# Low parts by TensorE and ScalarE, first bonus coefficients by TensorE, more of the weight fold in front

**Trace summary.** The page is one execution under the profiler, slowest core; times in us unless marked ns, Lnnn a source line. Parts: engine busy times, 40 slices in busy tenths (PEclk is TensorE's granted clock), DMA queues, the critical chain, the costliest instruction groups (busy, mean ns, idle before and its releaser), DMA issues.

```text
span 859.8 us, 18794 instructions
## 1 busy us (share of the span) xinstructions
PE 828.9 (96%) x8089; PEld 664.9 (77%) x8089; DVE 499.9 (58%) x651; ACT 338.6 (39%) x658; POOL 110.3 (13%) x86
## 2 busy tenths in 40 slices
PE   3989989999999999999999999999999999999998
PEld 1555767787788778777888888888888888888886
DVE  5999888797887887882354633433433433433332
ACT  3344463552552543633344523333333333323322
POOL 1102313322322323222000000000000000000000
PEclk9999999999999999999999999999999999999999
DMA  8855134142142251302202001001001000000000
GB/s 338 299 145 118 30 88 90 36 114 71 50 118 61 59 118 48 72 27 99 88 1 110 1 1 37 1 1 37 1 0 38 1 1 37 0 0 33 4 0 37
DMA packets 11980, 51.77 MB, mean 60 GB/s; under 512 B 1696, under 2 KB 1824, under 8 KB 10176
## 3 DMA queue, kind: packets, MB, share of 16 engines
q1 hardware_dynamic: 11472, 48.63, 19.4%
q10 hardware_dynamic: 432, 2.03, 0.6%
HBM read 45.94 MB, written 4.72 MB: 59 GB/s over the span
## 4 chain that ended last, share of the span: by engine, by line
PE 75%; DVE 20%; issue 3%; ACT 1%; DMA 1%; DVEq 0%; ACTq 0%
PE bank L874 23%; PE bank L675 15%; PE bank L896 11%; DVE X L480 9%; PE HB L896 8%; PE bank L688 5%; PE PT L896 4%; DVE XR L563 2%; PE HB L298 2%; PE HB L317 2%; DVE T L484 2%; DVE XR L609 1%; DVE ab L715 1%; DVE xl L504 1%; PE PT L351 1%
## 5 line engine op out<-in xcount | busy, mean ns | idle before, releaser
L1076 DVE SCALAR_TENSOR_TENSOR graw<-gt,bank 128x512 f32<-128x512 f32 x95 | 65.3, 688 | 169.3 <-ACT gt L983 169.3
L983 ACT ACTIVATE gt<-bank 128x512 f32<-128x512 f32 x95 | 56.8, 598 | 179.3 <-PE bank L874 179.3
L675 PE MATMUL bank<-xh,w12h 128*128 128x512 f32 x288 | 115.0, 399 | 0.1
L675 PE MATMUL bank<-xh,w12l 128*128 128x512 f32 x288 | 114.9, 399 | 0.0
L675 PE MATMUL bank<-xl,w12h 128*128 128x512 f32 x288 | 113.8, 395 | 0.0
L874 PE MATMUL bank<-zh,wih 128*128 128x512 f32 x288 | 112.0, 389 | 0.0
L874 PE MATMUL bank<-zl,wih 128*128 128x512 f32 x288 | 112.0, 389 | 0.0
L874 PE MATMUL bank<-zh,wil 128*128 128x512 f32 x288 | 112.0, 389 | 0.0
L1078 DVE TENSOR_TENSOR gl<-graw,gh 128x512 fp32r<-128x512 f32 x95 | 65.8, 692 | 66.4 <-ACT gh L987 66.4
L987 ACT ACTIVATE gh<-graw 128x512 fp32r<-128x512 f32 x95 | 60.0, 632 | 72.0 <-DVE graw L1076 72.0
L480 DVE TENSOR_TENSOR X<-X,T 128x1024 f32<-128x1024 f32 x60 | 83.1, 1386 | 2.5
(11 more groups left out here) (123 smaller groups left out, 1491.3 us busy)
## 6 DMA issues: line engine op xcount, KB each, us to landing
nrk<-in_rk SPq DMA_DIRECT2D x11, 768.0 KB, 7.3
X<-in_rkT SPq DMA_DIRECT2D x20, 384.0 KB, 6.8
nv<-in_vp SPq DMA_DIRECT2D x12, 512.0 KB, 4.0
out_y<-osb SPq DMA_DIRECT2D x18, 256.0 KB, 2.1
W<-in_wT SPq DMA_DIRECT2D x22, 192.0 KB, 3.4
w<-in_w3T SPq DMA_DIRECT2D x8, 512.0 KB, 8.1
w12raw<-in_w SPq DMA_DIRECT2D x3, 1024.0 KB, 12.0
wiraw<-in_w_in SPq DMA_DIRECT2D x1, 3072.0 KB, 10.3
```

Of the source, the lines that this page charges most:

```text
L675: last = nc.tensor.matmul((pa if kind == "a" else pb)[:, :], lhs, (xh, xl, xh)[part][par][:, kk, :], start=(i == 0), stop=(i == UP // 2 - 1))
L983: nc.scalar.activation(gt[:], hb[f % 2][:, :], ACT.Relu, bias=3.0).then_inc(act_t, 1)
L1076: nc.vector.scalar_tensor_tensor(graw[:], gt[:], 6.0, hb[f % 2][:, :], ALU.min, ALU.mult).then_inc(dve_g, 1)
```

**Old kernel.**

| what | value |
|---|---|
| median of 3 runs | 862.79 us |
| profiled execution, its own time | 861.91 us |
| its span, granted clock of TensorE | 859.8 us, 0.999 |
| TensorE, VectorE, ScalarE, GpSimd busy in the span | 828.9, 499.9, 338.6, 110.3 us |
| 0 to 12 us: TensorE and VectorE busy | 0.00, 1.69 us |
| 12 to 24 us | 8.49, 11.48 us |
| 24 to 36 us | 11.60, 11.09 us |
| 36 to 48 us | 11.44, 11.17 us |
| 95 to 150 us | 51.82, 47.95 us |
| 150 to 390 us, four stretches of 60 | 58.95, 59.56, 59.59, 59.53; 47.63, 48.86, 51.34, 48.76 us |
| first scores of rounds 0, 1, 2, 3 made by VectorE (L563), start | 21.80, 46.04, 72.55, 108.29 us |
| low parts of x in round 0, VectorE (L504) | 0.42 and 0.55 us |
| copy of the middle state in round 0, VectorE (L517) | 0.69 us |
| loads of rk[0] and of u, on ScalarE's queue ahead of X | 768 and 192 KB |

**Computes.**

```python
for t in range(S):                              # S = 768, state is D x D per head
    cur = einsum('bhd,bhe->bhde', u[None] * kt, vt)          # the bonus term
    y[:, :, t] = einsum('bhd,bhde->bhe', rt, state + cur)
    state = wt[:, :, :, None] * state + einsum('bhd,bhe->bhde', kt, vt)
x = y as (3072 tokens) x 384
h = (x @ w1) * (x @ w2) @ w3                    # 384 -> 1024 -> 1024
x = h @ w_out                                   # 1024 -> 384
h = x @ w_in                                    # 384 -> 2048
out = (h * clip(h + 3, 0, 6) / 6) @ w_out2      # 2048 -> 384
```

**Change tried.** The first bonus coefficients no longer come from rows of r and k: VectorE multiplies X's r and k planes into Dg, TensorE multiplies that by columns of u (8 small products) behind the first scores, and ScalarE copies the result; rk[0] is no longer loaded, and rk[1] is loaded without a wait, u for GpSimd later and on another queue. The low parts of the folded weights, and those of x in rounds 0 to 3, are made by adding minus the high part into the bank on TensorE (a product with minus identity) and a copy by ScalarE, in place of a subtraction by VectorE. In rounds 0 and 1 ScalarE copies the middle state. 12 instead of 8 fold products stand before round 0 and 25 instead of 24 behind each of rounds 0 and 1, so that 2 instead of 8 are left for round 2. w_out is loaded in 4 pieces instead of 2. The shares of the first feed-forward layer by slot are new in all rounds from 3 on. The guards on the products of 8 decays (`block_products`) move from slot 7 to slot 5 from round 3 on, and `pair_products` from slot 5 to slot 4 in rounds 0 and 1.

```diff
-FOLD_EARLY = 8
-FOLD_BEHIND = (4, 3, 2, 2, 2, 1, 2, 4, 4)
-FOLD_LATE = FOLD_EARLY + NG * sum(FOLD_BEHIND)
-
-FF1_WEIGHT = (2.9, 3.4, 3.1, 3.3, 2.3, 1.4, 0.8, 3.0, 4.6)
+FOLD_EARLY = 12
+FOLD_BEHIND = ((4, 3, 2, 2, 2, 2, 2, 4, 4), (4, 4, 3, 2, 2, 2, 2, 4, 2))
+FOLD_LATE = FOLD_EARLY + sum(sum(x) for x in FOLD_BEHIND)
+
+FF1_WEIGHT = (2.9, 3.4, 3.1, 3.3, 2.3, 2.6, 0.8, 2.6, 3.8)
+FF1_FIRST = (2.9, 3.4, 3.1, 3.3, 2.3, 1.4, 0.8, 3.0, 4.6)
...
 def behind(n, slot):
     if n < NG:
-        low = FOLD_EARLY + n * sum(FOLD_BEHIND) + sum(FOLD_BEHIND[:slot])
-        return FOLD[low:low + FOLD_BEHIND[slot]]
+        low = FOLD_EARLY + sum(sum(x) for x in FOLD_BEHIND[:n]) + sum(FOLD_BEHIND[n][:slot])
+        return FOLD[low:low + FOLD_BEHIND[n][slot]]
...
     cost = [3 if x[0] == "fold" else 1 for x in work]
-    low, high = ((n % NG + sum(FF1_WEIGHT[:x]) / sum(FF1_WEIGHT)) / NG * sum(cost) for x in (slot, slot + 1))
+    weight = FF1_WEIGHT if n > NG else FF1_FIRST
+    low, high = ((n % NG + sum(weight[:x]) / sum(weight)) / NG * sum(cost) for x in (slot, slot + 1))
...
     def load_rk(e, n):
-        if n:
-            e.wait_ge(dve_coef, n)
+        if n > 1:
+            e.wait_ge(dve_coef, n - 1)
...
+    def pe_x_rest(pe, n, g, par):
+
+        for bb, bank_ in ((0, PT[:, :]), (1, HB[:, 0, :])):
+            b = GB * g + bb
+            if n == 0 and bb == 0:
+                pe.wait_ge(act_neg, 1)
+            pe.wait_ge(act_x, 2 * n + bb + 1)
+            nc.tensor.matmul(bank_[:, 0:DM], neg[:], xh[par][:, :, b * T:(b + 1) * T], start=False, stop=True,
+                             skip_group_check=True).then_inc(pe_xl, 1)
...
         if slot == 0:
...
             pe_blocks(pe)
+            if n == 0:
+                pe_first_coef(pe)
...
         elif slot == 5:
-            pe.wait_ge(dve_mid, n + 1)
+            pe.wait_ge(*((act_mid, n + 1) if n < NG else (dve_mid, n + 1 - NG)))
...
         elif slot == 6:
...
             pe_y(pe, n, g, 1)
+        elif slot == 8 and n < EARLY:
+            pe_x_rest(pe, n, g, n // NG % 2)
...
+    def pe_first_coef(pe):
+
+        pe.wait_ge(dve_rk, 1)
+        pe.wait_ge(ud_in, 16)
+        for q in range(Q):
+            last = nc.tensor.matmul(pb[:, 0:2 * Q].rearrange("t (o q) -> t q o", q=Q)[:, q, :],
+                                    Dg[:, 2 * q:2 * q + 2, :].rearrange("p a t -> p (a t)"), ud[:, q % PAIRS, :],
+                                    start=True, stop=True)
+        last.then_inc(pe_coef, 1)
+
+    def act_first_coef(act):
+
+        act.wait_ge(pe_coef, 1)
+        nc.scalar.activation(coef[:], pb[:, 0:2 * Q], ACT.Copy).then_inc(act_coef, 1)
...
     def diagonals(act, n, o):
...
             act.wait_ge(setup_pool, 1)
-        act.wait_ge(dve_coef, n + 1)
         if n:
+            act.wait_ge(dve_coef, n)
             act.wait_ge(pe_S, n)
+        else:
+            act.wait_ge(act_coef, 1)
...
+        def x_rest(bb, bank_):
+            b = GB * g + bb
+            act.wait_ge(pe_xl, 2 * n + bb + 1)
+            nc.scalar.activation(xl[par][:, :, b * T:(b + 1) * T],
+                                 bank_[:, 0:DM].rearrange("p (k t) -> p k t", k=KD), ACT.Copy).then_inc(act_xl, 1)
...
         if slot == 0:
...
             nc.scalar.activation(AS[:], HB[:].rearrange("s o (q t) -> s (o q) t", t=HALF), ACT.Copy).then_inc(act_A, 1)
+            if n == 0:
+                act_first_coef(act)
         elif slot == 1:
             copies(act, n, 2)
-            if n:
-                diagonals(act, n, 0)
+            diagonals(act, n, 0)
         elif slot == 2:
-            if n:
-                diagonals(act, n, 1)
+            diagonals(act, n, 1)
...
                                      ACT.Copy).then_inc(act_K, 1)
+        elif slot == 4 and n < NG:
+            act.wait_ge(pe_S, n + 1)
+            nc.scalar.activation(mid[:].rearrange("p q c -> p (q c)"), HB[:, 0, :], ACT.Copy).then_inc(act_mid, 1)
...
         elif slot == 8 and n + 1 < ROUNDS:
+            if n < EARLY:
+                x_rest(0, PT)
+                x_rest(1, HB[:, 0])
...
         def middle_state():
             e.wait_ge(pe_S, n + 1)
-            if n < NG:
-                nc.vector.tensor_copy(mid[:], halves(0)).then_inc(dve_mid, 1)
-            else:
-                e.wait_ge(pool_dec, n + 1 - NG)
-                nc.vector.tensor_tensor(mid[:], halves(0), dec[:], ALU.add).then_inc(dve_mid, 1)
+            e.wait_ge(pool_dec, n + 1 - NG)
+            nc.vector.tensor_tensor(mid[:], halves(0), dec[:], ALU.add).then_inc(dve_mid, 1)
             if n < KEPT:
-                e.wait_ge(dve_mid, n + 1)
+                e.wait_ge(dve_mid, n + 1 - NG)
...
+
+        def left_of_first_state():
+            e.wait_ge(act_mid, n + 1)
+            ln.inc(nc.vector.tensor_tensor(dec[:], mid[:], by_block(1), ALU.mult))
...
         def first_updates(m):
-            e.wait_ge(x_in[m % 2], 16 + 32 * (m // 2))
+            e.wait_ge(*((x_in[m % 2], 16 + 32 * (m // 2)) if m else (dve_rk, 1)))
...
         def bonus(m):
-            if m:
-                e.wait_ge(pool_ruk, m)
-                e.wait_ge(act_dg, 2 * m)
+            e.wait_ge(pool_ruk, m)
+            e.wait_ge(act_dg, 2 * m)
...
-        def first_bonus_terms():
-            e.wait_ge(u_in, 16)
-            e.wait_ge(rk_in, 16)
-            ruk = nrk[:, 0]
-            ln.inc(nc.vector.tensor_tensor(ruk, ruk, ub[:].unsqueeze(2).to_broadcast([P, 2, GB, PAIRS * D]), ALU.mult))
-            ln.wait()
-            ruk = ruk.rearrange("t o b c -> t (o b c)")
-            ln.inc(nc.vector.tensor_tensor(ruk, nrk[:, 1].rearrange("t o b c -> t (o b c)"), ruk, ALU.mult))
-            ln.wait()
+        def first_products_of_r_and_k():
+            e.wait_ge(x_in[0], 16)
+            nc.vector.tensor_tensor(Dg[:].rearrange("p (q h) t -> p q (h t)", h=2), X[0][:, 0], X[0][:, 1],
+                                    ALU.mult).then_inc(dve_rk, 1)
...
         if slot < 0:
-            first_bonus_terms()
-            bonus(0)
...
             block_products()
+            first_products_of_r_and_k()
...
                 off_zero(n + 1)
+        elif slot == 4 and n < NG:
+            pair_products(n + 1)
         elif slot == 4:
             middle_state()
+        elif slot == 5 and n < NG:
+            left_of_first_state()
         elif slot == 5 and ahead:
             pair_products(n + 1)
+            if n > NG:
+                block_products()
         elif slot == 7:
-            x_lo(0, PT)
-            x_lo(1, HB[:, 0])
+            if n >= EARLY:
+                x_lo(0, PT)
+                x_lo(1, HB[:, 0])
...
                 new_state()
-            if ahead:
+            if ahead and n <= NG:
...
                         if f == 0:
-                            pe.wait_ge(dve_x, B * (m + 1))
+                            pe.wait_ge(*((act_xl, B * (m + 1)) if m < EARLY // NG else (dve_x, B * (m + 1 - EARLY // NG))))
...
-    def wo_load(e, half):
-
-        rows = slice(half * KF // 2, (half + 1) * KF // 2)
-        e.dma_start(wo_sb[:, rows, :], wo[:, rows, :]).then_inc(wo_in[half], 16)
+    def wo_load(e, q):
+
+        rows = slice(2 * q, 2 * q + 2)
+        e.dma_start(wo_sb[:, rows, :], wo[:, rows, :]).then_inc(wo_in[q], 16)
...
             if it >= KD:
-                pe.wait_ge(dve_wf, it - KD + 1)
-        if it == 0 and jt % (KF // 2) == 0:
-            pe.wait_ge(wo_in[jt // (KF // 2)], 16)
+                pe.wait_ge(act_wl, it - KD + 1)
+        if it == 0 and jt % 2 == 0:
+            pe.wait_ge(wo_in[jt // 2], 16)
...
-    def dve_fold(e, it):
-
-        e.wait_ge(act_wf, it + 1)
-        nc.vector.tensor_tensor(wfl[:, it, :], acc[it % KD][:, 0:DM], wfh[:, it, :].bitcast(FP32),
-                                ALU.subtract).then_inc(dve_wf, 1)
+
+    def pe_fold_rest(pe, it):
+
+        if it == 0:
+            pe.wait_ge(act_neg, 1)
+        pe.wait_ge(act_wf, it + 1)
+        nc.tensor.matmul(acc[it % KD][:, 0:DM], neg[:], wfh[:, it, :], start=False, stop=True,
+                         skip_group_check=True).then_inc(pe_wl, 1)
+
+    def act_fold_rest(act, it):
+
+        act.wait_ge(pe_wl, it + 1)
+        nc.scalar.activation(wfl[:, it, :], acc[it % KD][:, 0:DM], ACT.Copy).then_inc(act_wl, 1)
...
     def _(sync):
...
         w3_load(sync, 0)
-        for half in range(2):
-            wo_load(sync, half)
+        for q in range(4):
+            wo_load(sync, q)
...
         w3_load(sync, 2)
+        sync.dma_start(ub[:].rearrange("p o c -> p (o c)"), u.partition_broadcast(P)).then_inc(u_in, 16)
...
                 pe_behind(pe, n, slot)
+                for it in folded(*slot_before(n, slot)):
+                    pe_fold_rest(pe, it)
...
     def _(act):
-        act.dma_start(ub[:].rearrange("p o c -> p (o c)"), u.partition_broadcast(P)).then_inc(u_in, 16)
-        load_rk(act, 0)
         load_x(act, 0)
+        act.dma_start(ud[:].rearrange("p a o -> p (a o)"), uT).then_inc(ud_in, 16)
...
```

(37 more changed lines are left out.)

**Forecast.** From round 2 on TensorE alone was taken to set the pace, so the end moves by its lost idle time less its work gained. Terms -4.5 - 4 + 3.5 = -5 us gave 857.8 us, range 852.5 to 861.8.

**After the run.** The edit hardly moved the run time (-0.29%).

The changed kernel takes 860.65 us (median of 6, 858.64 to 861.76), the one before 863.17 us (median of 6, 862.6 to 863.55): ratio 0.9971, 95% interval 0.996 to 0.9982. It is faster by 2.5 us, half of what was forecast. (The kernel before was run again with each batch of experiments, at 863.17, 862.87 and 863.06 us, and each ratio is to its own batch. A difference between two of the other kernels is one of medians from different batches, so it can be off by up to about 1 us.) Its profiled execution took 861.76 us with a span of 860.0 us and a mean granted clock of 0.996; the four executions at 0.996 took 860.6 to 861.8 us, the two at 1.000 took 858.64 and 860.21 us.

The account below looks back on a forecast made before the run.

Parts of the forecast that it names:

- moving six fold products forward changes no sum: Fold products taken from round 2 and done earlier: claimed to leave TensorE's total unchanged, so no term in the sum.
- The time up to the first scores: Before round 0: first fold product at 9.5 us, first scores at 18.5 us, TensorE's idle time about 4.5 us less.
- VectorE relieved: Rounds 0 and 1: VectorE loses some 3.3 us a round; TensorE's gaps and waits for first scores shrink by 4 us.
- Work added on TensorE: 16 products with minus identity at 0.18 us, 2.9 us, and coefficient products about 0.6 us: 3.5 us added.
- The other side: New hand-overs from ScalarE stall in-order TensorE 0.5 to 1 us at each of twelve places: 865 us; slower 0.06.

**Why the gain was half of the forecast.**

The forecast was 857.8 us, 5 us below the time before; the measured time is 860.65 us, inside the range of 852.5 to 861.8, and faster as forecast. The step that failed is "moving six fold products forward changes no sum", a price of zero. The sum of the work is the same, but in round 2 the fold products were work for which TensorE waited for no other engine in the trace, and they kept the second column block of the feed-forward layer away from the first. Without them TensorE reached that block 2.8 us before ScalarE had copied the first one out and idled; in the profiled execution its granted clock then was 0.68, 0.50 and 0.69 in three stretches of 3 us, 3.4 us lost. With the fold counts of before alone put back the kernel took 857.5 us. With 12 products in front and 8 still left for round 2 it took 856.2 us, 4.4 us less than the change as made: that is the main cause of the missing half.

Point by point:

- **The time up to the first scores, forecast 4.5 us less.** The sum is nearly right, in part by luck. The first fold product started at 10.7 us (forecast 9.5, before 13.7; 9.9 to 10.2 in the profiles of the other kernels with the same loads), the first scores at 21.6 us (forecast 18.5, before 23.1). That is 1.5 us sooner with four more fold products done, worth 4 x 0.67 = 2.7 us: 4.2 us. The forecast took the pace of a running TensorE for the first products; they went at half of it until 16.5 us (see below). The start came 1.2 us late, and the slow products just filled the 1 us of waiting that the forecast had left before the scores, so the two misses nearly cancel in the idle time. No run changed this part alone.
- **VectorE relieved, forecast 4 us of waits less.** Right in kind, too small. With VectorE making the low parts of the folded weights and of x again, and the fold counts of before in both kernels, the time was 4.4 us longer (861.95 against 857.52 us), 3.7 us at equal clock. That is net of the 2.9 us of TensorE's products with minus identity, so it stands for 6.6 us of waits (the copy of the middle state, which the forecast counted too, stayed with ScalarE in both). The profiles agree: TensorE's waits for VectorE's two kinds of scores were 9.9 us in the one and 3.5 us in the other. The forecast counted the waits for the first scores and the gaps of 48 to 95 us, not those for the second scores behind 95 us (2.9 of 5.2 us in the kernel before); and 1.9 of its 3.9 us of waits for the first scores stand in front of round 0 and belonged to the term above. This part carried the gain.
- **The guards on the products of decays two slots earlier and new shares by slot, from round 3 on.** Without them 862.0 us, thus 1.35 us gained; the idle time from 150 to 420 us fell from 2.62 us without them to 1.23 us. The forecast had no term of its own for it.
- **Work added on TensorE, forecast 3.5 us.** The products with minus identity took the forecast 0.18 us, 2.9 us in all. The eight coefficient products took 1.9 us instead of the 0.6 us that the forecast put down without a working, so 4.8 us. A product of 2 columns was not cheap: its two weight loads came 0.12 us apart (below).
- **Six fold products moved, forecast 0.** The failed step: 4.4 us. How many are left for round 2 decides it, not how many stand in front: 12 in front with 8 kept for round 2 was the fastest of all. With 2 left instead of 8, TensorE's slot 1 of round 2 also holds 14 feed-forward products instead of 4, the first of the second column block among them. Whether it would have been enough to hold that block back from the slot was not run.
- **The other side, stalls of 0.5 to 1 us at each of twelve new hand-overs from ScalarE.** There was little of it: 0.8 us at one product with minus identity that waits for the high part (L832), the only wait for a new copy above 0.5 us in the profile. The stall that counted was at an old hand-over.

The measured terms add up to -4.2 - 6.6 - 1.35 + 4.8 + 4.4 = -2.95 us, against 2.5 us gained; they come from profiles and from different pairs of kernels, so they can't close better. Two errors of the forecast had opposite signs. With the relief of VectorE sized right and the moved products still at zero it would have been -4.5 - 6.6 + 3.5 = -7.6 us, further from the 2.5 us of the change as made and near the 6.8 us of the kernel with 8 fold products kept for round 2 (863.06 against 856.22 us in the same comparison).

How the 4.4 us divide between half clock and waits isn't settled. In the profiled execution the half clock is 3.4 us and the longer idle time 2.2 us. Moving only ScalarE's two copies forward in round 2 won 2.6 us (858.1 us) with a full clock, and with the idle time of 70 to 95 us not smaller (3.74 against 3.36 us) but in pieces of at most 1.6 us. But the two executions of the changed kernel whose clock was 1.000 still took 858.64 and 860.21 us, 2.4 and 4.0 us more than 856.22 us, and the four at 0.996 took 860.6 to 861.8 us. So the clock's part differs from execution to execution, and the waits cost something without it.

**What to carry to other kernels.**

Work that depends on nothing is not only so many microseconds: it is what an in-order engine does while the others are not ready. Before moving it to the front, look at what stands behind its old place, and which engine must have finished what by then. Where a program deals its work out to slots by weight, taking some away also shifts all the rest between slots. And a gap can cost more than its length: one of 2.8 us on TensorE was followed by 6.8 us of half clock in one profile (3.4 us lost) and by 3.4 us of it in another (1.7 us lost).

**What the runs showed of the hardware.**

**The clock after a wait.** The granted clock fell from 1.00 to 0.50 in four kernels, each time behind a wait of TensorE:

| the changed kernel, with | wait, and its end | at 0.50 | lost |
|---|---|---|---|
| nothing undone | 2.84 us, 84.9 us | 85.0 to 91.9 us | 3.4 us |
| guards and shares from round 3 on undone | 2.84 us, 83.4 us | 85.1 to 88.5 us | 1.7 us |
| fold counts of before (8 in front) | 1.28 us, 19.2 us | 22.1 to 25.5 us | 1.7 us |
| the same, low parts by VectorE | 2.40 us, 19.2 us | 19.6 to 29.9 us | 5.1 us |

From 12 to 20 us TensorE worked 6.72 us in the third and 5.60 us in the fourth. The clock stayed at 1.00 behind a wait of 1.85 us before the first scores in the kernel before, behind one of 1.4 us in round 2 with 12 in front and 8 left, and with 3.74 us of idle time in pieces of at most 1.6 us where ScalarE's two copies had been moved. So in these rows the length of a wait alone does not tell whether the clock falls, nor for how long. The Trainium skill, "TensorE: Matmul & The Clock Gate", Part 1 (the HAM clock gate), says that the throttled state is the default and activity releases it; the profiles fit it, with 0.50 right behind a wait and 1.00 again after TensorE had worked without a gap.

**The pace at the start.** The first fold products go at half pace. Weight loads (PEld) of TensorE in the kernel before and in the one after:

```profile
17.00 0.34 PEld L762 LDWEIGHTS bank<-wo_sb,w 128*128 128x128 f32 x1 [0.30 <-issue]
17.64 0.34 PEld L762 LDWEIGHTS bank<-wo_sb,w 128*128 128x128 f32 x1 [0.30 <-issue]
18.21 2.45 PEld L762 LDWEIGHTS bank<-wo_sb,w 128*128 128x128 f32 x8 [0.24 <-issue]
```

```profile
15.27 0.34 PEld L816 LDWEIGHTS bank<-wo_sb,w 128*128 128x128 f32 x1 [0.30 <-issue]
15.91 0.34 PEld L816 LDWEIGHTS bank<-wo_sb,w 128*128 128x128 f32 x1 [0.30 <-issue]
16.55 4.50 PEld L816 LDWEIGHTS bank<-wo_sb,w 128*128 128x128 f32 x14 [0.30 <-issue]
```

A record follows the last after 0.64 us, later after 0.31 to 0.33 us, though the column of the granted clock says 1.00 for this stretch. A load of 128x128 took 0.34 us there, as it did in round 2 of the changed kernel at a granted clock of 0.50 (0.33 us), and 0.19 us at 1.00. So the start most likely ran at half clock, unrecorded. The slow part lasted 4.5 us before (13.7 to 18.2) and 5.9 us after (10.7 to 16.5), so starting 3 us sooner won less than 3 us. What the length of the slow part depends on was not tested.

**A product of 2 columns.** The coefficient products of the changed kernel:

```profile
L441 PEld LDWEIGHTS bank<-ud,Dg x16: 186/192/192, 22.7 to 24.4; 128*128 128x128 f32 x16
L441 PE MATMUL bank<-ud,Dg x16: 251/251/272, 22.7 to 24.4; 128*128 128x2 f32 x16
```

16 records in 1.95 us are 0.12 us each, for 2 columns; an fp32r product of 512 columns took 0.24 us, with a single record. The Trainium skill, same page, "LDWEIGHTS (loading the stationary operand)", gives the load as the number of weight columns divided by 1.2, in ns, which is 107 ns for 128; the trace is near it, with 122 ns from one to the next. (The rows above give a load and a product longer durations, 0.19 and 0.25 us, because neighbours overlap.) Two records for each fp32 product make 0.24 us a product. That the loads set this pace is argued from the distance; no run shows it.
